# Transform and two MLPs on one core: batch 1's first stage, half of the first weight fold and the second MLP's weight splits in the start-up slots, tiles of one batch

## The chip, the cores and the metric

One NeuronCore of a Trainium2 chip runs the whole program. The metric is the device time of one execution in microseconds. The core's engines work side by side and meet in semaphores: TensorE (PE in the profile), VectorE (DVE), ScalarE (ACT), GpSimd (POOL) and SyncE (SP), which here only issues DMAs and waits.

## What is computed

The input `x` is 2 batches of 3008 rows and 256 columns, all in float32. A discrete Fourier transform runs over the rows and over the columns, of which the real part is kept; its 6016 rows then go through two MLPs:

```python
X = np.fft.fft(x, axis=1)
X = np.fft.fft(X, axis=2)
x = X.real.astype(np.float32).reshape(B * S, D)
# first MLP: w_in (256 x 2048), w_out (2048 x 256)
h = x @ w_in
g = np.where(h >= 1, h, np.where(h <= -1, 0.0, (h + 1) ** 2 / 4.0))
y = g @ w_out
# second MLP: its own w_in, w_out
h2 = y @ w_in2
g2 = np.maximum(0.01 * h2, h2)
out = g2 @ w_out2
```

## The kernel before

3008 = 47 x 64. The row transform is done in two stages. Stage 1 sums over the 47 (`f_raw`, a 94 x 96 matrix that holds both batches) in 16 chunks of 4 of the 64 columns; each chunk's result goes through `s1` to the DRAM tensor `scratch`. Stage 2 reads `z` back from there, and sums over the 64 with twiddle factors (`tw`). The column transform isn't done at all: it is folded into the first MLP's input weights (`fold_w`), as an even half `w1e`, an odd half `w1o`, and `w1m`, the alternating sums of each weight row, for column 128. VectorE and ScalarE prepare x for that by adding and subtracting mirrored columns (`fold_x`, `edge`).

All large products run as three products of a high and a low part (`_hi`, `_lo`, type fp32r): the high part is a ScalarE cast, the low part a subtraction on VectorE or GpSimd. Stage 1, stage 2 and the folds are plain f32 products.

**Stages.** First comes a start phase: 16 chunks (`stage1`), and behind the first three of every four one part of the fold of a quarter of the weights (`fold_w(t, kind)`, kinds 0 to 2; kind 0 is 8 products of one column for `w1m`). Then `stage2(0)`, `stage2(1)` make the first tile. Then 192 units follow: 12 tiles of 512 result rows (2 of the 24 row frequencies, both batches, each with its mirror image, 4 x 128 rows) times 16 blocks of 128 hidden columns. The work is a pipeline over slots g = 0, 1, 2, ..., written by hand in every engine's `slot(g, j)`. In slot g TensorE does `hidden2(g - 19)`, `sum1(g - 3)`, `sum2(g - 20)` and `hidden1(g)`, the four products of a unit in the two MLPs; up to slot 19 `hidden1` stands ahead of `sum1`. VectorE does in slot g, in this order: `e_full` of unit g - 1 (waits for `hidden1`), the maximum `top` of unit g - 2 (waits for ScalarE's `a`), `g_lo` of unit g - 3 (waits for ScalarE's `g_hi`), two `h` of unit g - 1, `maximum` of unit g - 19, and the product `h` of unit g - 2, here called *mul*. Slots 0 to 18 hold no second MLP: they are the **fill slots**. `LOOP0` slots are written out, the rest is in a hardware loop of 16 slots an iteration.

The second MLP's weights are loaded (`load_w2`), and split by ScalarE (`split_w2`) and GpSimd (`split_w2_lo`), as 8 jobs of 128 x 1024: jobs 0 and 1 stand ahead of slot 0, the others in slots 2, 5, ..., 17. ScalarE's order has job 0 ahead of the first tile's `split_x1`. In the last tile one of the four groups of 128 rows has no use, since the mirror image of frequency 0 is itself, and `cols2` leaves it out: `hidden2` has 384 columns there and `sum2` three groups.

All DMAs are issued by SyncE, in one order. Lines of this kernel:

```python
LAG_B1, LAG_A2, LAG_B2 = 3, FB + 3, FB + 4        # L28: 3, 19, 20
return (g + 4) // 3 if g % 3 == 2 and g <= 17 else None     # w2_job
return ROWS if n // FB < TILES - 1 else ROWS - P            # cols2
```

## Time and profile before

| | |
|---|---|
| median of 3 runs | 1097.33 us (1096.41 to 1098.96) |
| the profiled execution's own time | 1096.07 us |
| its span, first to last instruction | 1094.3 us |
| mean granted TensorE clock | 0.976 |
| TensorE busy | 1047.5 us, 96% of the span |
| VectorE, ScalarE, GpSimd busy | 72%, 49%, 24% |
| moved by DMA | 36.92 MB |

The profiled execution is 1.26 us under the median. TensorE is busy nearly everywhere but its share is an average: in the first 170 us it is busy 142 us, at a clock that moves between its two levels, and behind that it has no gaps. In the chain of work that ended last TensorE holds 84% of the span, VectorE 6%.

In rows of the timeline the columns are: start in us from the span's start, duration in us, engine, line, operation, output<-inputs, shapes, count, and in brackets the idle time before it with what ended it. A matmul's duration overlaps the next one's, so TensorE's pace is read from the starts.

### The profile page before, as it was taken

Reading aid. Unit: us, or ns where it says so; the run is one execution under the profiler, and the core shown is the slowest. Engines: PE = TensorE matmul, PEld = TensorE weight load, DVE = VectorE, ACT = ScalarE, POOL = GpSimd, SP = SyncE. Lnnn points to the kernel's source line nnn. Section 1 sums busy time; section 2 is a strip of 40 time slices with the busy share of each in tenths; the row PEclk is TensorE's granted clock in tenths of the full one; section 3 lists DMA queues with packets and bytes.
Section 4 is the critical chain, followed back from the end, with each engine's and each line's share of the span. In section 5 each row is a group of like instructions: output and inputs, shape, how many; then the busy total and the mean of one; then the engine's idle time right before and its main releaser. Section 6 shows DMA issues by size and latency. Waiting matters only on the chain.

```text
span 1094.3 us, 18124 instructions
## 1 busy us (share of the span) xinstructions
PE 1047.5 (96%) x6072; PEld 896.3 (82%) x6072; DVE 784.9 (72%) x1454; ACT 533.0 (49%) x908; POOL 264.5 (24%) x204
## 2 busy tenths in 40 slices
PE   7967779999999999999999999999999999999998
PEld 3445458888888888888988888889888888888897
DVE  4517786787787777777787787787787787787742
ACT  3423344455454454454554554555455455454543
POOL 0002112222222222222222222222222222222243
PEclk9877979999999999999999999999999999999999
DMA  9943010001001001001001001001001001000000
GB/s 265 286 132 101 20 48 1 1 6 43 0 5 44 0 5 43 0 5 43 0 5 43 0 9 39 0 14 34 0 14 34 0 18 30 0 23 2 1 21 15
DMA packets 27597, 36.92 MB, mean 34 GB/s; under 512 B 2891, under 2 KB 18006, under 8 KB 27574
## 3 DMA queue, kind: packets, MB, share of 16 engines
q1 hardware_dynamic: 27574, 36.63, 11.7%
q8 instruction: 13, 0.21, 0.1%
q14 instruction: 10, 0.08, 0.0%
HBM read 24.15 MB, written 12.46 MB: 33 GB/s over the span
## 4 chain that ended last, share of the span: by engine, by line
PE 84%; DVE 6%; issue 4%; ACT 2%; POOL 2%; DMA 2%; SPq 0%; POOLq 0%; ACTq 0%
PE p_h L338 21%; PE p_y2a L338 12%; PE p_y2b L338 12%; PE p_eo L338 12%; PE p_y1a L338 12%; PE p_y1b L338 11%; DVE g_lo L730 2%; POOL g_lo L307 2%; DVE h L773 2%; PE p_se L338 1%; PE p_so L338 1%; ACT a L608 1%; DMA wraw<-w_in 1%; DVE h L767 0%; DVE h L753 0%
## 5 line engine op out<-in xcount | busy, mean ns | idle before, releaser
L307 POOL TENSOR_TENSOR g_lo<-g,g_hi 128x512 fp32r<-128x512 f32 (+1 forms) x192 | 244.7, 1274 | 691.1 <-DVE g_lo L730 669.2
L747 DVE SCALAR_TENSOR_TENSOR e_full<-xm,w1m,p_eo 128x256 f32<-128x256 f32 x183 | 87.8, 480 | 202.7 <-PE p_eo L338 202.6
L617 ACT ACTIVATE g<-p_h 128x512 f32<-128x512 f32 (+1 forms) x184 | 109.4, 595 | 222.0 <-PE p_h L338 220.8
L624 ACT CAST g_hi<-g 128x512 fp32r<-128x512 f32 (+1 forms) x192 | 117.8, 613 | 188.8 <-DVE g L736 183.8
L773 DVE SCALAR_TENSOR_TENSOR h<-a,h 128x512 f32<-128x512 f32 x192 | 170.1, 886 | 0.0
L601 ACT CAST g_hi<-h 128x512 fp32r<-128x512 f32 x192 | 119.3, 621 | 69.6 <-DVE h L773 67.4
L753 DVE TENSOR_TENSOR h<-h,a 128x512 f32<-128x512 f32 x192 | 132.7, 691 | 18.9 <-ACT a L608 17.7
L338 PE MATMUL p_h<-y_hi,wi_hi 128*128 128x512 f32 (+1 forms) x368 | 144.6, 393 | 0.8 <-ACT y_hi L649 0.8
L338 PE MATMUL p_h<-y_hi,wi_lo 128*128 128x512 f32 (+1 forms) x368 | 144.2, 392 | 0.0
L338 PE MATMUL p_h<-y_lo,wi_hi 128*128 128x512 f32 (+1 forms) x368 | 142.6, 393 | 0.0
L608 ACT ACTIVATE a<-h,half 128x512 f32<-128x512 f32 x192 | 138.5, 721 | 2.5 <-DVE h L767 2.5
L736 DVE TENSOR_TENSOR g<-p_h,g 128x512 f32<-128x512 f32 (+1 forms) x184 | 124.5, 677 | 15.1 <-ACT g L617 15.1
L730 DVE TENSOR_TENSOR g_lo<-h,g_hi 128x512 fp32r<-128x512 f32 x192 | 131.4, 684 | 0.7 <-ACT g_hi L601 0.7
L338 PE MATMUL p_y2a<-wo_hi,g_hi 128*128 128x256 f32 x384 | 99.7, 282 | 0.6 <-ACT g_hi L624 0.6
L338 PE MATMUL p_y2a<-wo_lo,g_hi 128*128 128x256 f32 x384 | 99.2, 280 | 0.0
L338 PE MATMUL p_y2b<-wo_hi,g_hi 128*128 128x256 f32 x368 | 96.1, 281 | 0.0
L338 PE MATMUL p_y2b<-wo_lo,g_hi 128*128 128x256 f32 x368 | 95.7, 282 | 0.0
L338 PE MATMUL p_y1a<-g_lo,wo_hi 128*128 128x512 f32 x192 | 79.4, 414 | 13.0 <-DVE g_lo L730 13.0
L338 PE MATMUL p_y1a<-g_hi,wo_hi 128*128 128x512 f32 x192 | 78.5, 409 | 9.7 <-ACT g_hi L601 9.7
L338 PEld LDWEIGHTS p_h<-y_hi,wi_lo 128*128 128x128 f32 x368 | 69.3, 188 | 15.1
L338 PE MATMUL p_y2a<-wo_hi,g_lo 128*128 128x256 f32 x384 | 80.2, 290 | 0.1
L338 PEld LDWEIGHTS p_y2a<-wo_hi,g_hi 128*128 128x128 f32 x384 | 72.0, 188 | 8.9 <-ACT g_hi L624 0.8
(109 smaller groups left out, 2150.4 us busy)
## 6 DMA issues: line engine op xcount, KB each, us to landing
stage_scratch<-s SPq DMA_DIRECT2D x32, 192.0 KB, 4.0
z<-stage_scratch SPq DMA_DIRECT2D x24, 256.0 KB, 3.1
x_raw<-x SPq DMA_DIRECT2D x16, 320.0 KB
out<-y_out SPq DMA_DIRECT2D x12, 256.0 KB, 2.0
out<-y_out SPq DMA_DIRECT2D x22, 128.0 KB, 2.3
wi_raw<-w_in SPq DMA_DIRECT2D x4, 512.0 KB, 6.6
wo_raw<-w_out SPq DMA_DIRECT2D x4, 512.0 KB, 6.1
wraw<-w_in SPq DMA_DIRECT2D x4, 512.0 KB, 6.2
```

What stands on the lines that cost most here:

```text
L307: nc.gpsimd.tensor_tensor(g2_lo[l2 % 2][:, 0:w], g2[l2 % 2][:, 0:w], f32(g2_hi[l2 % 2][:, 0:w]), ALU.subtract).then_inc(g2_lo_done, 1)
L338: return nc.tensor.matmul(ps, lhsT, rhs, start=start, stop=stop, skip_group_check=skip)
L601: nc.scalar.copy(g1_hi[l % 2][:], h1[l % 4][:]).then_inc(g1_hi_done, 1)
L608: nc.scalar.activation(a1[m % 2][:], h1[m % 4][:], ACT.Relu, bias=half[:], scale=0.5).then_inc(a1_done, 1)
L617: nc.scalar.mul(g2[n2 % 2][:, 0:w], h2_bank(n2)[:, 0:w], 0.01).then_inc(leak_done, 1)
L624: nc.scalar.copy(g2_hi[n2 % 2][:, 0:w], g2[n2 % 2][:, 0:w]).then_inc(g2_hi_done, 1)
L730: nc.vector.tensor_tensor(g1_lo[l % 2][:], h1[l % 4][:], f32(g1_hi[l % 2][:]), ALU.subtract).then_inc(g1_lo_done, 1)
L736: nc.vector.tensor_tensor(g2[n2 % 2][:, 0:w], h2_bank(n2)[:, 0:w], g2[n2 % 2][:, 0:w], ALU.max).then_inc(g2_done, 1)
L747: nc.vector.scalar_tensor_tensor(e_full[n % 2][:], xm[:], w1m[:, f:f + 1], eo_bank(n)[:, 0:PAIRS], ALU.mult, ALU.add).then_inc(e_done, 1)
L753: nc.vector.tensor_tensor(h1[m % 4][:], h1[m % 4][:], a1[m % 2][:], ALU.max).then_inc(top_done, 1)
L773: nc.vector.scalar_tensor_tensor(h1[m % 4][:], a1[m % 2][:], 1.0, h1[m % 4][:], ALU.min, ALU.mult).then_inc(g1_done, 1)
```

## The change

- **Stage 1 by batch.** `f_raw` now holds two halves of the 64 (each partition carries 32 columns), so one batch takes 8 chunks. Only batch 0's 8 chunks stand in the start phase. Batch 1's 8 chunks stand in the fill slots: `edge` and `fold_x` at the end of slots 2, 4, ..., 16 on ScalarE and VectorE, `stage1` at the end of slots 3, 5, ..., 17 on TensorE, `copy_stage1` first in slots 4, 6, ..., 18 on ScalarE.
- **Tiles of one batch.** A tile is 4 frequencies of one batch; tiles 0 to 5 are batch 0's. The last tile now leaves out 64 rows where it left out 128 (`cols2`), and `sum2` has four groups in it, the fourth with 64 rows. Tile 5 leaves out nothing.
- **Weight sums.** The odd half's first row is always zero, so its column of the transform matrix now makes the alternating sums. `fold_w(t)` has two kinds and no one-column products; ScalarE copies that row out (`m_row`) and it goes to `w1m` through DRAM (`store_m`, `load_m`), and a mask (`odd_mask`) clears it in the weights.
- **Fold.** Quarters 0 and 1 are folded behind chunk 7, quarters 2 and 3 in slots 0 and 1, the splits of `w_out1` in the start phase and in slots 2, 5 and 7.
- **Second MLP's splits.** Slots 16, 17, 19, 21, ..., 29, the low parts on VectorE instead of GpSimd, at the end of the slot; loads two jobs ahead.
- **ScalarE's order.** `upper` (`a`) now stands ahead of `split_g1` (`g_hi`) in every slot.
- **Output.** Four DMAs of 64 rows a tile instead of three. The first 37 slots are written out instead of 21.

The diff, cut:

```diff
-NCH = R1 // CH
+NCH = HALF // CH
 RING = 4
-ROUNDS = NCH // RING
+QUARTERS = 4
 TILES = K2H // 2
-PAIRS = 2 * BATCH * R1
+GROUPS = 4
+PAIRS = GROUPS * R1
 ROWS = 2 * PAIRS
 FB = FF // P
 CW = 2 * P + 1
...
-LOOP0 = LAG_B2 + 1
-LOOPS = TILES - 2
+LOOP0 = LAG_B2 + 1 + FB
+LOOPS = TILES - 3
+W2_SLOT = {16: 0, 17: 1, 19: 2, 21: 3, 23: 4, 25: 5, 27: 6, 29: 7}
...
+        def batch1_chunk(g, first):
+            k = g - first
+            return NCH + k // 2 if k % 2 == 0 and 0 <= k < 2 * NCH else None
...
-            return ROWS if n // FB < TILES - 1 else ROWS - P
+            return ROWS if n // FB < TILES - 1 else ROWS - R1
...
+            for c in range(NCH):
+                store_stage1(c)
+            store_m(0)
             for b in range(RING):
...
             for q in range(2):
-                sp.dma_start(tw[q][:], twid[:, q * P:(q + 1) * P]).then_inc(t_in[q], 16)
-            for b in range(RING):
-                sp.wait_ge(s1_out[b], 32 * ROUNDS)
-            load_z(0, 0, first=True)
-            load_z(1, 1, first=True)
+                load_z(q, q)
+            load_m(0)
+            store_m(1)
+            load_wi(2)
+            load_wi(3)
+            for c in range(NCH, NCH + 2):
+                load_x(c)
+            load_m(1)
+            for t in range(1, QUARTERS):
+                load_wo(t)
+            for c in range(NCH + 2, NCH + RING):
+                load_x(c)
...
+            def slot(g, j, bt):
+                if g in (1, 3):
+                    t = 2 + g // 2
+                    store_m(t)
+                c = batch1_chunk(g, 3)
+                if c is not None and c + RING < 2 * NCH:
+                    load_x(c + RING)
+                c = batch1_chunk(g, 4)
+                if c is not None:
+                    store_stage1(c)
+                if g in (2, 4):
+                    load_m(1 + g // 2)
+                if g in (8, 10):
+                    load_w2(g // 2 - 4)
+                if w2_job(g - 1) is not None and w2_job(g - 1) + 2 < 8:
+                    load_w2(w2_job(g - 1) + 2)
...
-            def split_w2_lo(job):
-                pool.wait_ge(w2_hi_done, job + 1)
-                nc.gpsimd.tensor_tensor(w2_part(job, False), w2_raw(job), f32(w2_part(job, True)),
-                                        ALU.subtract).then_inc(w2_lo_done, 1)
-            split_w2_lo(0)
-            split_w2_lo(1)
...
+            def fold_w(t):
...
+                for kind in range(2):
+                    cols = slice(kind * P, (kind + 1) * P)
                     for k in range(2):
-                        last = mm(p_fold[kind][:], c_raw[:, k, cols], wi_raw[:, k, t * 512:(t + 1) * 512], start=(k == 0),
-                                  stop=(k == 1))
...
-                    if b < 3:
-                        fold_w(j, b)
+                        last = mm(p_fold[t][kind][:], c_raw[:, k, cols], wi_raw[:, k, t * 512:(t + 1) * 512],
+                                  start=(k == 0), stop=(k == 1))
+                    last.then_inc(fold_done, 1)
             pe.wait_ge(f_in, 16)
-            for j in range(ROUNDS):
-                round_(j)
+            for c in range(NCH):
+                stage1(c)
+            fold_w(0)
+            fold_w(1)
...
-                               for r in range(cols2(n2) // P)]
+                               for r in range(4)]
+                    if cols2(n2) < ROWS:
+                        groups2[3] = (p_y2[1][0:R1, D:2 * D], slice(3 * P, cols2(n2)), 3)
+                    if n2 < FB and f % 4 == 0:
+                        pe.wait_ge(w2_lo_done, f // 2 + 2)
+                    if n2 == 0:
+                        pe.wait_ge(s1_copied, 2 * NCH)
...
@@ -514,6 +568,13 @@
                 for stage in ([hidden2, hidden1, sum1, next_tile] if g <= LAG_A2 else
                               [hidden2, sum1, sum2, next_tile, hidden1]):
                     stage(g, j)
+                if g < 2:
+                    fold_w(2 + g)
+                c = batch1_chunk(g, 3)
+                if c is not None:
+                    if c == NCH:
+                        pe.wait_ge(fold_lo, 2 * QUARTERS)
+                    stage1(c)
...
+            def copy_stage1(c):
+                b = s1_buf(c)
...
+            def fold_out(t):
+                act.wait_ge(fold_done, 2 * t + 1)
+                nc.scalar.copy(quarter(w1e_hi, t), folded(t, 0)).then_inc(fold_hi, 1)
+                act.wait_ge(fold_done, 2 * t + 2)
+                nc.scalar.mul(quarter(w1o_hi, t), folded(t, 1), odd_mask).then_inc(fold_hi, 1)
+                if t > 0:
+                    act.wait_ge(m_out, 16 * t)
+                nc.scalar.copy(m_row[:], p_fold[t][1][0:1, :]).then_inc(m_done, 1)
...
                 m, l, n2 = g - 2, g - LAG_B1, g - LAG_A2
+                if batch1_chunk(g, 4) is not None:
+                    copy_stage1(batch1_chunk(g, 4))
+                if 0 <= m < UNITS:
+                    upper(m, j)
                 if 0 <= l < UNITS:
                     split_g1(l, j)
                 if g % FB == 0 and 0 < g < UNITS:
                     split_x1(g // FB + j, False)
-                if 0 <= m < UNITS:
...
                 if 0 <= n2 < UNITS:
                     split_g2(n2, j)
+                if batch1_chunk(g, 2) is not None:
+                    edge(batch1_chunk(g, 2))
+                if g < 2:
+                    fold_out(2 + g)
+                if g in (2, 5, 7):
+                    split_wo(1 + g // 3)
                 if w2_job(g) is not None:
                     split_w2(w2_job(g))
...
+            def split_w2(job):
+                dve.wait_ge(w2_hi_done, job + 1)
+                nc.vector.tensor_tensor(w2_part(job, False), w2_raw(job), f32(w2_part(job, True)),
+                                        ALU.subtract).then_inc(w2_lo_done, 1)
...
+                if batch1_chunk(g, 2) is not None:
+                    fold_x(batch1_chunk(g, 2))
+                if g < 2:
+                    fold_out(2 + g)
+                if g in (2, 5, 7):
+                    split_wo(1 + g // 3)
+                if w2_job(g) is not None:
+                    split_w2(w2_job(g))
```

How the orders change, at three places. ScalarE in fill slots 5 and 6, before (the last row of slot 4 first; `a<-h` is `upper`, `g_hi<-h` is `split_g1`):

```order
L608 ACTIVATE a_0<-h_2,half 128x512
L601 CAST g_hi<-h_2 128x512
L608 ACTIVATE a_1<-h_3,half 128x512
L591 CAST wi_hi<-wraw 128x2x512
L601 CAST g_hi<-h_3 128x512
L608 ACTIVATE a_0<-h_0,half 128x512
```

and now, from `upper` of slot 5 on (`s<-p_y2` is `copy_stage1`, the first work of slot 6):

```order
L660 ACTIVATE a_1<-h_3,half 128x512
L653 CAST g_hi<-h_2 128x512
L598 CAST wo_hi<-wo_raw 128x1024
L606 COPY s_1<-p_y2a 96x512
L606 COPY s_1<-p_y2b 96x512
L660 ACTIVATE a_0<-h_0,half 128x512
L653 CAST g_hi<-h_3 128x512
L594 COPY x_eo<-x_raw 94x8
```

`upper` moved ahead of `g_hi`, and in the even slots two copies of a chunk stand ahead of both. TensorE at the end of slot 5 and the start of slot 6, before:

```order
L338 MATMUL p_y1a<-g_lo,wo_hi 128x512
L338 MATMUL p_y1b<-g_lo,wo_hi 128x512
L338 MATMUL p_eo<-xe_hi,w1e_hi 128x256
```

and now:

```order
L392 MATMUL p_y1a<-g_lo,wo_hi 128x512
L392 MATMUL p_y1b<-g_lo,wo_hi 128x512
L392 MATMUL p_y2a<-x_eo,f_raw 96x512
L392 MATMUL p_y2b<-x_eo,f_raw 96x512
L392 MATMUL p_eo<-xe_hi,w1e_hi 128x256
```

The two products of `stage1` (f32, 512 columns) moved in behind the last product of `sum1`, which waits for VectorE's `g_lo`. SyncE from the last store of stage 1 on, before:

```order
L196 DMA stage_scratch<-s_3 48x4x256 x2
L239 DMA tw<-twid 128x128 x2
L234 DMA z<-stage_scratch 128x512 x2
L209 DMA wraw<-w_in 128x2x512 x4
```

and now, from the last of batch 0's stores on:

```order
L228 DMA stage_scratch<-s_3 96x1024
L246 DMA alternating_sums<-m_row 1x512
L257 DMA z<-stage_scratch 128x2x256 x2
L250 DMA w1m<-alternating_sums 128x4
L246 DMA alternating_sums<-m_row 1x512
L232 DMA wi_raw<-w_in 128x2x512 x2
L220 DMA x_raw<-x 80x1024
```

The store of the first weight sums moved in ahead of the two loads of `z`; the loads of the second MLP's weights are gone from here.

## Rows read from the trace of the kernel before

**Rows 1.** Busy time by stretch: PE, PEld, DVE, ACT, POOL (count), PEclk, DMA share, GB/s.
```profile
0.00:30.00 30.00, 23.21 (x63) 11.93 (x64) 15.31 (x25) 10.73 (x23) 0.20 (x4) 0.98 0.93 265
100.00:140.00 40.00, 28.68 (x124) 19.41 (x124) 31.72 (x55) 14.26 (x22) 8.11 (x4) 0.91 0.09 27
140.00:164.00 24.00, 17.64 (x56) 12.65 (x57) 19.77 (x37) 10.75 (x19) 2.39 (x1) 0.68 0.16 55
200.00:300.00 100.00, 99.59 (x614) 88.56 (x613) 75.47 (x142) 50.82 (x87) 24.66 (x19) 1.00 0.05 14
```

**Rows 2.** The chain that ended last, first 80 us: start, us, what.
```profile
8.78 1.71 PE p_y1b L338 x2
...
65.37 0.87 PE p_y2b L338 x2
66.27 1.07 ACT s L544 x2
...
67.72 3.10 DMA stage_scratch<-s
```

**Rows 3.** Timeline, start phase: VectorE on x and a weight split, stage 2, first `hidden1`.
```profile
5.36 0.68 DVE L674 TENSOR_TENSOR x_eo<-x_raw 94x508 f32<-94x508 f32 x1 [4.48 <-DMA x_raw<-x]
...
16.87 1.22 DVE L692 TENSOR_TENSOR wo_lo<-wo_raw,wo_hi 128x1024 fp32r<-128x1024 f32 x1
...
73.74 1.09 PE L338 MATMUL p_se<-tw,z 128*128 128x64 f32 x4 [7.51 <-DMA z<-stage_scratch]
...
80.04 0.58 PE L338 MATMUL p_eo<-xe_hi,w1e_hi 128*128 128x256 f32 x1 [0.84 <-ACT xo_hi L587]
```

**Rows 4.** Timeline, one fill slot of 3.9 us.
```profile
118.56 0.72 ACT L608 ACTIVATE a<-h,half 128x512 f32<-128x512 f32 x1
...
119.31 0.69 DVE L753 TENSOR_TENSOR h<-h,a 128x512 f32<-128x512 f32 x1 [0.92 <-ACT a L608]
...
119.92 0.69 DVE L730 TENSOR_TENSOR g_lo<-h,g_hi 128x512 fp32r<-128x512 f32 x1
...
120.66 0.50 PE L338 MATMUL p_y1a<-g_lo,wo_hi 128*128 128x512 f32 x1 [0.76 <-DVE g_lo L730]
...
121.19 0.69 DVE L773 SCALAR_TENSOR_TENSOR h<-a,h 128x512 f32<-128x512 f32 x1
...
121.79 0.47 DVE L747 SCALAR_TENSOR_TENSOR e_full<-xm,w1m,p_eo 128x256 f32<-128x256 f32 x1
...
121.91 0.62 ACT L601 CAST g_hi<-h 128x512 fp32r<-128x512 f32 x1 [2.62 <-DVE h L773]
...
122.43 0.72 ACT L608 ACTIVATE a<-h,half 128x512 f32<-128x512 f32 x1
```

**Rows 5.** Timeline, fill slots of 5.4 us, with GpSimd at work beside VectorE.
```profile
111.04 2.55 POOL L321 TENSOR_TENSOR wo_lo<-wraw,wo_hi 128x1024 fp32r<-128x1024 f32 x1 [10.57 <-ACT wo_hi L591]
...
111.93 2.21 DVE L773 SCALAR_TENSOR_TENSOR h<-a,h 128x512 f32<-128x512 f32 x1
...
141.09 0.50 PE L338 MATMUL p_y1a<-g_hi,wo_hi 128*128 128x512 f32 x1 [1.82 <-ACT g_hi L601]
```

**Rows 6.** Timeline, VectorE: first instruction of slots 19 and 21.
```profile
159.60 0.47 DVE L747 SCALAR_TENSOR_TENSOR e_full<-xm,w1m,p_eo 128x256 f32<-128x256 f32 x1
...
170.93 0.48 DVE L747 SCALAR_TENSOR_TENSOR e_full<-xm,w1m,p_eo 128x256 f32<-128x256 f32 x1 [1.61 <-PE p_eo L338]
```

**Rows 7.** Timeline, last tile: VectorE 12 units apart, TensorE, the last stores.
```profile
1060.45 0.56 DVE L736 TENSOR_TENSOR g<-p_eo,g 128x384 f32<-128x384 f32 x1 [1.74 <-ACT g L617]
...
1086.48 0.33 PE L338 MATMUL p_eo<-y_hi,wi_lo 128*128 128x384 f32 x1
...
1086.66 0.28 PE L338 MATMUL p_y2a<-wo_hi,g_hi 128*128 128x256 f32 x1
...
1087.38 0.56 DVE L736 TENSOR_TENSOR g<-p_eo,g 128x384 f32<-128x384 f32 x1 [1.74 <-ACT g L617]
...
1090.90 0.34 SPq L267 DMA_DIRECT2D out<-y_out  x1
```

More of the change, by code:

```diff
@@ L213, in _, with load_z, load_tw @@
+            z_v = scratch.rearrange("(g p) d -> p g d", p=P)
+            tw_v = twid.rearrange("p (g c) -> p g c", c=P)
+            def load_z(m, q):
+                sp.dma_start(z[q][:], z_v[:, bass.ds(m * 2, 2), :]).then_inc(z_in[q], 16)
+            def load_tw(m, q):
+                sp.dma_start(tw[q][:], tw_v[:, bass.ds(m * 2, 2), :]).then_inc(t_in[q], 16)
+            for c in range(RING):
+                load_x(c)
             sp.dma_start(c_raw[:], coltf.rearrange("(k p) c -> p k c", p=P)).then_inc(c_in, 16)
@@ L275, in slot @@
-            def slot(g, j):
-                if w2_job(g) is not None:
-                    load_w2(w2_job(g))
+                for q in range(2):
+                    n = 1 if q == 1 and isinstance(tile, int) and tile % (TILES // 2) == TILES // 2 - 1 else 2
+                    sp.dma_start(out_v[bt * R1:(bt + 1) * R1, bass.ds((mir + 2 * q) * D, n * D)],
+                                 y_out[q * R1:(q + 1) * R1, 2:2 + n, :].rearrange("p r d -> p (r d)")).then_inc(y_written, 16)
+            def slot(g, j, bt):
[14 more added lines that the diff above has]
+                    load_w2(w2_job(g - 1) + 2)
@@ L543, in copy_stage1 @@
                 for a in range(2):
-                    last = nc.scalar.copy(s1[b][:, a, :], (p_y1 if b % 2 == 0 else p_y2)[a][0:96, :])
+                    last = nc.scalar.copy(s1[b][:, a, :], (p_y1 if c < NCH and c % 2 == 0 else p_y2)[a][0:96, :])
                 last.then_inc(s1_copied, 1)
-            def fold_out(t, kind):
-                act.wait_ge(fold_done, 3 * t + (kind + 1))
-                nc.scalar.copy([w1e_hi, w1o_hi][kind - 1][:, bass.ds(t * 512, 512)],
-                               p_fold[kind][:]).then_inc(fold_hi, 1)
@@ L574, in copy_r @@
+            edge(0)
+            edge(1)
+            for c in range(NCH):
+                if c + 2 < NCH:
+                    edge(c + 2)
+                copy_stage1(c)
+            fold_out(0)
+            split_wo(0)
+            fold_out(1)
             def copy_r(tile):
@@ L716, in split_x1 @@
+            for c in range(NCH):
+                fold_x(c)
+            fold_out(0)
+            split_wo(0)
+            fold_out(1)
             def split_x1(tile):
```

344 lines of the change are left out of this document (153 added, 191 removed).

## The prediction

> **What bounds the kernel now.** I read the busy time by stretch first. From 200 us on TensorE is the bound: 99.59 of 100 us busy at granted clock 1.00 [rows 1]. The time in which it is not lies ahead of some 170 us, so everything the change can win lies there, and I read the rest as three lengths: start phase, fill slots, last tile.
>
> *Start phase.* TensorE works through 16 chunks and four folds until 66.24, copies and a store follow (3.10 us), stage 2 begins at 73.74 and `hidden1(0)` at 80.04 [rows 2, 3]. DMA is nearly full in it: share 0.93 at 265 GB/s over the first 30 us [rows 1].
>
> *Fill slots.* TensorE is busy 28.68 of 40 us, VectorE 31.72 [rows 1]. Neither is full: a slot is a loop of handoffs. From *mul* (121.19) to ScalarE's `g_hi` 0.72, from there to `a` 0.52 (behind it in ScalarE's order), from `a` to `top` 0.75, from `top` to `g_lo` 0.61, from there to *mul* 1.27: 3.87 us round [rows 4]. `hidden2(0)` follows in slot 19; VectorE enters slot 19 at 159.60, slot 21 at 170.93 [rows 6]. Behind that a slot is TensorE's 4.9 us whatever happens on the others. So the sum needs only one date, when VectorE enters slot 21, and the length of the last tile.
>
> **Start phase, new.** Chunks: TensorE still starts at about 6.8 us, two products a chunk (the profile shows each as two pieces), each 0.87 us at the high level of the clock (2.4 GHz) and 1.71 at the low one (1.2 GHz) [rows 2]. VectorE needs 2 x 0.61 us a chunk. The data of chunk 7 has 3.9 MB ahead of it, at 265 GB/s 15 us, so landed by some 18 us. Two chunks at the low clock, then six at 1.74: chunk 7 ends at 23 to 26 us. But the stores share the DMA with all else that is queued: x 3.1, constants and one weight quarter 0.8, two more quarters 1.05, `tw` 0.26 and the stores 3.15, together 8.35 MB; at 265 GB/s they end at 31.5 us [rows 1]. I take 30.5 for the last store. Folds 0 and 1 (8 products of 0.87, 7 us) run on TensorE meanwhile, to 30 or 33 us, and `store_m(0)`, which SyncE now has ahead of the loads of `z`, waits for ScalarE's copy of fold 0 at about 28: hidden by the stores, by 2 us or so. `z` lands 2.8 us behind its issue (issued behind 70.9, used at 73.74), at 33.5. From stage 2 to `hidden1(0)` it is 6.3 us in the old kernel, at the low clock [rows 3]; without the wait for the second MLP's job 0 and with the same clock about 5.5: `hidden1(0)` at **39 us**, 41 earlier than now.
>
> Slots 0 to 2: folds 2 and 3 (3.5 us each at the high clock) stand between `hidden1(0)`, `hidden1(1)` and `hidden1(2)`, so fold 3 ends near 50. ScalarE's third row copy waits for a DMA that is queued behind some 4 MB of x and weights (35 us + 15 = 50), then 0.6; VectorE's last low part ends at 51.8, then `top`, `h`, *mul*, `fold_x` and a split of 1.22 us [rows 3]: VectorE enters slot 3 at **56.5**.
>
> **Fill slots, new: a pair of slots.** Odd slot, counted from VectorE's `e_full` = 0: `e_full` 0.47, `top` 0.61, `g_lo` to *mul* 1.27, *mul* 0.60, sum 2.95 [rows 4]. Nothing waits in it, since `a` now comes ahead of `g_hi` and was made in the slot before; that is what the new order wins, 3.9 to 2.95. But TensorE's chunk goes behind the last products of `sum1`: `g_lo` starts at 1.04, TensorE follows 0.74 later [rows 4], two products 0.6 us, chunk 1.74 and 0.2 to the end: the even slot's copy starts at 4.3. Two copies 1.07 [rows 2], `a` at 5.3, `top` at 5.3 + 0.75 = 6.1, where VectorE stood ready at 3.4. This is the new wait, 2.6 us in each of 8 even slots; the high part `g_hi` comes at 6.0 and costs nothing more. Then `top` 0.61, `g_lo` to *mul* 1.27, *mul* 0.60, `fold_x` 1.21: **9.8 us a pair**, against 8.8 as now (two slots of 3.9, every third 5.4 [rows 5]).
>
> From slot 3 to slot 17 seven pairs, 68.3; the second tile's stage 2 in slot 11, 0.9; in slot 16 `split_x1` behind the copy, 2.0, and weight job 0, 1.2: slot 17 at 128.9. Splits in slots 5, 7, 17 lie in the 2.6 us. Slot 18 ends with the two `y_lo`, slot 19 begins at 139, slot 21 9.9 us later (11.3 now, of which 1.6 are a low clock): **148.9 against 170.93, 22.0 us earlier**.
>
> **The clock.** A product of 256 columns takes 0.12 us [rows 7], so a slot's six of 256 and six of 512 take 2.1; that is 54% of 3.9 us, and 60% of a new pair (2 x 2.1 + 1.74 in 9.8). The stretch 100 to 140, mostly slots of 3.9, has granted clock 0.91 [rows 1]. But the clock fell behind a slot of 5.4 us with a gap of 1.82 us (141.09 [rows 5]), and 140 to 164 has 0.68 [rows 1]. The new pair has one gap of 1.8 us as well, behind denser work. At the low level the chunk and the two products ahead of it take 2.15 us more, all on the chain. I take two of the eight pairs low: **+4.3**.
>
> **Behind slot 21.** Six weight jobs of 1.22 us (VectorE) in every second slot from 19 to 29: VectorE has 75.47 of 100 us [rows 1], so 1.2 free a slot and 2.4 in two: hidden but for slips, **+1.5** (bounds 0 and 7.3, all six exposed).
>
> Here a rule speaks against the change. *Mul* took 2.21 us instead of 0.69 where GpSimd's split ran beside it [rows 4, 5]; that price leaves the fill slots with the move of the splits, and is in the 9.8. The Trainium skill, page SBUF — State Buffer, section "Who interferes with whom", says that a VectorE instruction with two SBUF inputs contends with a GpSimd instruction that reads SBUF, and that the later one waits. By that rule, the trace agrees, the six late jobs, which read two SBUF tensors, could each wait for GpSimd's `g_lo`.
>
> **Last tile.** It has 16 units. Now 12 units take 1087.38 - 1060.45, 2.24 us each [rows 7]. `hidden2`: six products, 0.18 us apart at 384 columns (1086.48, 1086.66), 1.05; at 448 columns 1.05 x 448/384 = 1.23. `sum2`: nine of 0.12 us, now twelve: 1.42, if a product with 64 rows held costs as much as one with 128, since 256 columns stream in both. That is 2.65, and it also covers today's 0.13 of waiting. 16 x 0.41 = 6.5, and one more DMA issue (0.34 [rows 7]) and a wider copy: **+7.0**. If 64 held rows went at half price it were 4.2.
>
> **Sum.** Profiled time 1096.07 - 22.0 + 4.3 + 1.5 + 7.0 = 1086.9. The median of the runs stands 1.26 above the profiled execution: **1088**.
>
> **Rivals.**
> *R1, the clock stays high.* Against it speaks the 1.8 us gap, for it the 60%. 1088 - 4.3 = 1084; with a DMA start 3 us quicker (share 0.93 at 30 us holds 1 KB pieces of `scratch`, which become 4 KB) 1081.
> *R2, slower: the low clock through the fill.* Place: from stage 2 to slot 21. TensorE is half as fast in chunks, folds and sums: 8 x 2.15 = 17.2 instead of 4.3, folds 2 and 3 another 3.5 beyond what I gave, slots 19 and 20 another 1.6: 1088 + 18 = 1106. It decides from about six low pairs of eight with low folds (1100). For it: 0.68 over 24 us, in the stretch with the same kind of gaps.
> *R3, half of that.* Four or five pairs low, 1093 to 1098; also what comes out if the late jobs hit GpSimd each time (6 x 1.22 = 7.3 instead of 1.5).
> *R4, it doesn't start early.* SyncE is in one order, and `z` waits behind `store_m(0)`. If ScalarE's copies of fold 0 are late (low clock in the fold: 3.5 us more), `z` slips by 2 to 4 us: 1091.
>
> **Chances.** Forecast with R4 (1084 to 1092) 0.48, R1 (1078 to 1084) 0.18, R3 0.20, R2 0.14. Of R3 a bit over half lies within 0.2% of 1097.3 (1095.1 to 1099.5, about what a measurement of this kernel can tell from no change). Faster 0.76, same 0.12, slower 0.12. The range leaves out the low end of R1 and the worse half of R2: 1078 to 1101.
>
> **What would show it.** `hidden1(0)` at 39 (36 to 42) us; the copy of a chunk on ScalarE ahead of `a`, and VectorE idle 2.6 us ahead of `top` in every second fill slot; pairs 9.8 us apart, or 12 where the granted clock is half; `e_full` of slot 21 at 149; the last tile's units 2.65 us apart. Wrong would be: pairs under 9 us (then the chunk's place hurts less than worked out), slots 19 to 30 longer than 5 us, or `z` later than 37 us.

## The result, and the profile after

| | before | after |
|---|---|---|
| median of 4 runs, us | 1097.78 (1096.41 to 1098.96) | 1086.13 (1084.99 to 1086.28) |
| span of the profiled execution, us | 1094.3 | 1084.4 |
| mean granted clock of TensorE | 0.976 | 0.995 |

The ratio is 0.9892, with an interval of 0.9875 to 0.9909: 1.1% faster, 11.6 us, against the forecast of 1088. The total was met; the road to it was another one, in the start phase and behind it.

The chain that ended last, of the kernel after (start, us, what), answers to [rows 2] and to the stage 2 row of [rows 3]:

```profile
6.97 1.99 PE p_y1a L392 x2
8.96 1.71 PE p_y1b L392 x2
...
32.85 1.71 PE p_y2b L392 x2
34.56 2.24 PE p_se L392 x4
36.80 1.72 PE p_so L392 x4
...
43.02 0.63 PE p_se L392 x4
...
52.84 6.80 DMA alternating_sums<-m_row
59.66 0.58 ACT m_row L616
```

All 16 products of stage 1 take 1.71 us, the price of the low clock level (1.2 GHz); the price falls to the high level's (0.43 us for one 512-column product of the fold, 1.72 for four) only inside the first fold. Then one DMA of 2 KB holds the chain for 6.80 us.

Busy time by stretch, in the columns of [rows 1]:

```profile
0.00:30.00 30.00, 23.03 (x27) 7.76 (x28) 10.30 (x17) 8.82 (x21) 0.20 (x4) 1.00 0.84 243
...
128.00:132.00 4.00, 1.09 (x4) 0.62 (x3) 0.93 (x3) 3.69 (x8) 0.00 (x0) 0.88 0.41 118
132.00:136.00 4.00, 4.00 (x18) 3.54 (x19) 4.00 (x8) 2.27 (x4) 0.00 (x0) 0.69 0.07 14
200.00:300.00 100.00, 98.78 (x604) 87.48 (x602) 77.59 (x147) 49.52 (x87) 25.87 (x20) 1.00 0.07 17
```

The column reads 1.00 in the first 30 us, although each product there has the length of the low level. The trace's record of the granted clock begins only at 35.5 us, inside the first fold, with the rise to the high level, and the column counts time without a record as 1.00. So it is in every trace here: the record of the kernel before begins at 18.8 us, inside its first fold too. Ahead of that the durations tell the level, and the means 0.976 and 0.995 of the table, which count unequal stretches without a record as full, can't be set against each other. The record is low from 59.4 to 66.2 us, and from there to 200 us in one place only, slot 16.

A pair of fill slots, VectorE's timeline (start, length, instruction, idle time before it), in place of [rows 4]:

```profile
84.80 0.47 DVE L798 SCALAR_TENSOR_TENSOR e_full<-xm,w1m,p_eo 128x256 f32<-128x256 f32 x1
...
87.66 1.22 DVE L751 TENSOR_TENSOR wo_lo<-wo_raw,wo_hi 128x1024 fp32r<-128x1024 f32 x1
88.79 0.47 DVE L798 SCALAR_TENSOR_TENSOR e_full<-xm,w1m,p_h 128x256 f32<-128x256 f32 x1
90.73 0.69 DVE L804 TENSOR_TENSOR h<-h,a 128x512 f32<-128x512 f32 x1 [1.47 <-ACT a L660]
...
94.40 0.47 DVE L798 SCALAR_TENSOR_TENSOR e_full<-xm,w1m,p_eo 128x256 f32<-128x256 f32 x1
```

And ScalarE's timeline in the same pair:

```profile
89.02 0.58 ACT L606 COPY s<-p_y2a 96x512 f32<-96x512 f32 x1 [3.71 <-PE p_y2b L392]
89.50 0.58 ACT L606 COPY s<-p_y2b 96x512 f32<-96x512 f32 x1
89.98 0.73 ACT L660 ACTIVATE a<-h,half 128x512 f32<-128x512 f32 x1
```

84.80 to 94.40 is 9.60 us a pair (9.8 was predicted). The odd slot runs without a gap. In the even one VectorE waits for `a`, which stands behind the two copies, and these wait for TensorE's chunk. Here the wait is 1.47 us, because the split of `wo_raw` (1.14 from start to start) lies in it; without it it is 2.61. VectorE's `e_full` opens slot 3 at 65.59, slot 17 at 136.54 and slot 21 at 156.87, where [rows 6] have 170.93.

The last tile, VectorE's timeline, against [rows 7]:

```profile
1041.84 0.62 DVE L785 TENSOR_TENSOR g<-p_h,g 128x448 f32<-128x448 f32 x1 [2.06 <-ACT g L669]
...
1076.08 0.62 DVE L785 TENSOR_TENSOR g<-p_eo,g 128x448 f32<-128x448 f32 x1 [2.01 <-ACT g L669]
```

These two rows are 13 units apart: 34.24 us, 2.63 each (2.24 before).

**The balance of the two spans**, which differ by 9.9 us: slot 21 begins 14.1 earlier; slots with a late weight job cost 2.1; the last tile costs 7.3; and 5.2 more are won in the full slots between, of which the prediction knew nothing. A full slot (from one `hidden2` to the next, mean of 108) took 4.930 us before and takes 4.897. It shows in the mean length of the products of `hidden2` between 300 and 900 us (grouped by shape; busy us, then mean ns of one). Before:

```profile
L338 PE MATMUL p_h<-y_hi,wi_hi 128*128 128x512 f32 x236 | 93.0, 394 | 0.0
```

After:

```profile
L392 PE MATMUL p_h<-y_hi,wi_hi 128*128 128x512 f32 x238 | 92.6, 389 | 0.0
```

The records overlap; from start to start they stand 0.2320 us apart before and 0.2275 after. Six a slot make 0.027 of the 0.033 us.

### The profile page after: what moved, and what is told of

The parts are those of the page before. It is cut to its first block, busy times and chain, and to the rows that moved or that the text cites. A ratio compares the mean times of both kernels' runs of the same rounds, so it can differ in the third digit from the quotient of the medians.

```text
span 1084.4 us, 17823 instructions
## 1 busy us (share of the span) xinstructions
PE 1031.7 (95%) x6056; PEld 886.0 (82%) x6056; DVE 780.8 (72%) x1458; ACT 518.0 (48%) x912; POOL 246.4 (23%) x196
## 4 chain that ended last, share of the span: by engine, by line
PE 86%; DVE 8%; issue 3%; ACT 2%; DMA 1%; SPq 0%; ACTq 0%; DVEq 0%
PE p_h L392 21%; PE p_y2a L392 14%; PE p_y2b L392 14%; PE p_eo L392 12%; PE p_y1a L392 12%; PE p_y1b L392 12%; DVE h L804 2%; DVE g_lo L779 2%; PE p_so L392 1%; PE p_se L392 1%; DMA alternating_sums<-m_row 1%; DVE e_full L798 1%; DVE x_eo L737 1%; ACT a L660 0%; DVE xo_lo L768 0%
## 5 line engine op out<-in xcount | busy, mean ns | idle before, releaser
L822 DVE SCALAR_TENSOR_TENSOR h<-a,h 128x512 f32<-128x512 f32 x192 | 161.2, 840 | 0.0
L653 ACT CAST g_hi<-h 128x512 fp32r<-128x512 f32 x192 | 116.0, 604 | 0.0
L392 PE MATMUL p_y2b<-wo_lo,g_hi 128*128 128x256 f32 (+1 forms) x384 | 99.9, 281 | 0.0
L392 PE MATMUL p_y2b<-wo_hi,g_hi 128*128 128x256 f32 (+1 forms) x384 | 99.8, 282 | 0.0
L392 PEld LDWEIGHTS p_y2a<-wo_lo,g_hi 128*128 128x128 f32 x384 | 72.3, 188 | 8.0
```

Source lines behind the costliest of these rows:

```text
L392: return nc.tensor.matmul(ps, lhsT, rhs, start=start, stop=stop, skip_group_check=skip)
L653: nc.scalar.copy(g1_hi[l % 2][:], h1[l % 4][:]).then_inc(g1_hi_done, 1)
L822: nc.vector.scalar_tensor_tensor(h1[m % 4][:], a1[m % 2][:], 1.0, h1[m % 4][:], ALU.min, ALU.mult).then_inc(g1_done, 1)
```

## The experiments

Each is compared with runs of the kernel before on the same chip, whose medians lay between 1096.9 and 1098.1; the ratios are to these. Differences to the changed kernel are against its 1086.1, often across chips, and so hold only to about 1 us. Times inside a run are those of its one profiled execution.

**1. The fold of the first quarter of `w_in` (`fold_w(0)`) ahead of most of stage 1.** The changed kernel, with

```
-            fold_w(0)
+                if c == 2:
+                    fold_w(0)
```

inside the loop over the chunks.

> The changed kernel with fold_w(0) on TensorE behind chunk 2 instead of behind chunk 7; no work added or removed. Theory A (products of stage 1 alone, 94 rows by 96 columns, leave TensorE at its low clock; the fold's products of 128 by 128 raise it): stage 1's products stay at 1.71 us up to the fold at about 17 us, then 0.86; TensorE ends the start phase at 32 to 34 us instead of 42, z is used at 35 to 37 instead of 43, and the time falls by 5 to 8 us against the changed kernel, to 1078 to 1081. Rival B (the clock rises some fixed time after the first product or is held down by the DMA traffic of the first 30 us, whatever runs): products stay at 1.71 us behind the fold as well, same time, 1086. Rival C (it rises with the fold and falls again in the five chunks behind it): 2 to 4 us.

1081.7 us (1079.31 to 1085.25), ratio 0.9861 [0.9835, 0.9886]. TensorE's timeline:

```profile
15.37 1.91 PE L392 MATMUL p_y1b<-x_eo,f_raw 94*96 94x512 f32 x2
17.08 3.40 PE L392 MATMUL p_se<-wi_raw,c_raw 128*128 128x512 f32 x4
20.32 1.88 PE L392 MATMUL p_so<-wi_raw,c_raw 128*128 128x512 f32 x4
22.04 1.02 PE L392 MATMUL p_y2a<-x_eo,f_raw 94*96 94x512 f32 x2
...
37.85 1.09 PE L392 MATMUL p_se<-tw,z 128*128 128x64 f32 x4 [3.64 <-DMA z<-stage_scratch]
```

The products of stage 1 ahead of the fold start 1.71 apart, those behind it 0.86, to the last. So the fold lifts the clock, stage 1 by itself does not (27 us of it in the changed kernel did not), and once lifted it holds through ten of its products. What it is in the fold that does it (its weights are 128 x 128, those of stage 1 are 94 x 96) no run separates. Of the 8.5 us that these save, 4.4 arrive: the fold itself took a microsecond more here (3.24 us for its first four products, 2.28 in the changed kernel), z is used 5.2 us earlier, and TensorE now idles 3.64 for it with the clock low behind it, so that slot 1 opens only 1.4 us earlier. Slot 3 opens 4.7 us earlier, since the loads behind z are issued 6.6 us earlier and ScalarE's last row copy no longer waits (run 6 shows the row). The trace of before held this already: there a fold stands between the chunks (timeline of TensorE):

```profile
15.35 1.91 PE L338 MATMUL p_y2b<-x_eo,f_raw 94*96 94x512 f32 x2
17.05 2.73 PE L338 MATMUL p_eo<-wi_raw,c_raw 128*128 128x512 f32 x4
19.62 1.02 PE L338 MATMUL p_y1a<-x_eo,f_raw 94*96 94x512 f32 x2
...
26.49 1.84 PE L338 MATMUL p_se<-c_raw,wi_raw 128*128 128x1 f32 x16
28.20 1.23 PE L338 MATMUL p_y2a<-x_eo,f_raw 94*96 94x512 f32 x2
29.22 1.91 PE L338 MATMUL p_y2b<-x_eo,f_raw 94*96 94x512 f32 x2
```

The clock rises in the fold, and falls again behind the 16 one-column products of the old weight sums (the record is low from 29.0 to 32.4 us).

**2. ScalarE's old order in the changed kernel**: `g_hi` ahead of `a` again.

```
-                if 0 <= m < UNITS:
-                    upper(m, j)
 ...
+                if 0 <= m < UNITS:
+                    upper(m, j)
```

> The changed kernel with ScalarE's old order, split_g1 and split_x1 ahead of upper, in every slot. Theory A (the new order takes the way mul, g_hi, a, top out of every fill slot, and is also what made a full slot 4.895 instead of 4.926 us): an odd fill slot 3.87 instead of 2.95, an even one 0.5 to 0.6 longer, 16 slots: +11 to +12; full slots back at 4.926, +5: 1101 to 1103, slower than before. Rival B (the full slots' 0.03 us come from elsewhere, as the loop's code or the move of work from GpSimd): +11 only, 1097.

1092.3 us (1090.84 to 1094.83), ratio 0.9955 [0.9943, 0.9968]: 6 us slower than the change. In an even slot VectorE waits for `a` 0.5 us longer, 3.12 against 2.61 in slot 4 (timeline of VectorE):

```profile
67.96 0.47 DVE L798 SCALAR_TENSOR_TENSOR e_full<-xm,w1m,p_h 128x256 f32<-128x256 f32 x1
71.55 0.69 DVE L804 TENSOR_TENSOR h<-h,a 128x512 f32<-128x512 f32 x1 [3.12 <-ACT a L660]
```

Only slot 10 waits 3.65, behind a stretch in which TensorE has the low clock. The odd slots stay at 2.86 us, which is why it costs less than expected: while VectorE waits in the even slot, ScalarE gets far enough ahead to have the next `a` ready in either order. Slot 21 comes 3.0 us later than in the changed kernel, and the rest of the difference comes behind it. Full slots keep the products of `hidden2` 0.228 us apart, so the order is not what quickened these; but a full slot takes 4.914 us where the changed kernel's takes 4.897, most of the difference in the products of `sum2`. So the order has a part in the full slots too, of some 0.017 us each in this kernel; in the kernel before (run 3) it is 0.003.

The clock fell three times in slots 4 to 9 of this run, for 3.4 us each, although TensorE had no gap over 0.97 us there; the changed kernel held with gaps of 1.58. Busy time by stretch:

```profile
84.00:88.00 4.00, 3.86 (x14) 2.84 (x13) 4.00 (x9) 2.18 (x3) 0.00 (x0) 0.68 0.40 109
```

The length of the longest gap does not tell which pair falls.

**3. The new ScalarE order alone, in the kernel before** (the same few lines moved the other way).

> The kernel before with nothing changed but ScalarE's order, upper ahead of split_g1. Theory A: 12 fill slots of 3.87 us fall to about 3.0, the 5 with a weight split by about 0.9 too, together -13 to -15; full slots 4.895, -5: 1078 to 1080, thus faster than the whole change. Rival B (in the kernel before the slots are held by something else too, GpSimd's splits or the half clock, and the full slots don't move): -5 to -8, 1090 to 1093.

1082.5 us (1081.31 to 1084.11), ratio 0.9866 [0.985, 0.9883]. This one part gives more than the whole change. VectorE's timeline, one fill slot:

```profile
98.72 0.47 DVE L747 SCALAR_TENSOR_TENSOR e_full<-xm,w1m,p_h 128x256 f32<-128x256 f32 x1
99.11 0.68 DVE L753 TENSOR_TENSOR h<-h,a 128x512 f32<-128x512 f32 x1
...
101.58 0.47 DVE L747 SCALAR_TENSOR_TENSOR e_full<-xm,w1m,p_eo 128x256 f32<-128x256 f32 x1
```

2.86 us instead of 3.87 and no gap left on VectorE; slot 21 at 157.60. All else in the change, an earlier start of the fill by 33 us included, puts slot 21 at 156.87, and then pays 7.3 for the last tile and 2.1 for the late jobs, against 5.2 won in the full slots: about 3.6 us the worse together (medians of 1086.1 and 1082.5).

**4. The copy of the chunk behind `a` and `g_hi`**, in the changed kernel.

```
-                if batch1_chunk(g, 4) is not None:
-                    copy_stage1(batch1_chunk(g, 4))
 ...
+                if batch1_chunk(g, 4) is not None:
+                    copy_stage1(batch1_chunk(g, 4))
```

> The changed kernel with copy_stage1 on ScalarE behind upper and split_g1 in the even fill slots instead of ahead of them. Theory A (the wait of 2.6 us in every even slot is VectorE waiting for a, which waits for two copies, which wait for TensorE's chunk): the wait goes, a pair of slots falls from 9.6 to 7.2 to 7.6 us, eight pairs: -16 to -19, to 1067 to 1070. Rival B (the chunk itself holds the pair: the next slot's sum1 and hidden1 stand behind it on TensorE, and with less idle time a pair can't fall below 8.5): -8, 1078.

1069.4 us (1068.23 to 1069.79), ratio 0.9742 [0.9726, 0.9758]. VectorE's timeline:

```profile
82.75 1.22 DVE L751 TENSOR_TENSOR wo_lo<-wo_raw,wo_hi 128x1024 fp32r<-128x1024 f32 x1
83.89 0.47 DVE L798 SCALAR_TENSOR_TENSOR e_full<-xm,w1m,p_h 128x256 f32<-128x256 f32 x1
84.28 0.68 DVE L804 TENSOR_TENSOR h<-h,a 128x512 f32<-128x512 f32 x1
...
87.95 0.47 DVE L798 SCALAR_TENSOR_TENSOR e_full<-xm,w1m,p_eo 128x256 f32<-128x256 f32 x1
```

The wait is gone from the even slots up to 14 (in slot 16 VectorE still waits 2.54 us, there for `xo_hi`); a pair is 79.90 to 87.95, 8.05 us, all of it VectorE's own work (2 x 2.86, the split 1.14, two halves of `fold_x` 1.20). That is 16.7 us off the changed kernel: the wait that the prediction named cost more than the change won. Against run 3 it is 13.1 us: with the copy out of the way, the rest of the change is worth that much more than the order alone.

**5. Two `m_row` buffers**, in the changed kernel.

```
-        m_row = sb("m_row", [1, 512], F32)
+        m_row = sb("m_row", [1, 2, 512], F32)
 ...
-                if t > 0:
-                    act.wait_ge(m_out, 16 * t)
+                if t > 1:
+                    act.wait_ge(m_out, 16 * (t - 1))
```

> The changed kernel with one edit: the buffer m_row, out of which the row of weight sums is stored, is doubled, so that ScalarE's fourth copy no longer waits until the third store has landed (in the trace of after the transfer of alternating_sums for m ran from 52.84 to 59.64 us, ScalarE idled 3.17 us at its m_row line, VectorE 4.90 us until 60.34 and TensorE 6.32 us until 62.80). Theory A, that this one buffer holds up the last fold: the three waits shrink by about 3.2 us, slot 3 begins at about 62.4 us instead of 65.59, the granted clock no longer falls there, and the time is 1082 to 1083.5 us against 1086.1. Rival B, that the z row and the batches of stage 2 are bound by the transfers themselves, so that the wait moves to another one: slot 3 stays within 1 us of 65.59 and the time within 1085 to 1087.

1086.8 us (1085.65 to 1087.42), ratio 0.9907 [0.989, 0.9923]: nothing won. The wait of 3.2 us is gone where expected (ScalarE copies the last row at 57.43 instead of 59.66, though this execution was a microsecond late by then, the first four products of its first fold having taken 3.22 us instead of 2.28), and slot 3 opens at 63.34 instead of 65.59. But the granted clock is low longer, 13.7 us from 61.4 on instead of 6.8 from 59.4 on. The changed kernel, by stretch:

```profile
64.00:68.00 4.00, 2.88 (x10) 1.85 (x9) 4.00 (x8) 0.01 (x1) 0.00 (x0) 0.72 0.34 96
68.00:72.00 4.00, 2.48 (x11) 1.23 (x9) 1.39 (x3) 2.19 (x5) 0.00 (x0) 1.00 0.08 26
```

With two rows:

```profile
64.00:68.00 4.00, 2.93 (x5) 1.55 (x6) 2.67 (x6) 0.00 (x0) 0.00 (x0) 0.50 0.20 67
68.00:72.00 4.00, 3.00 (x9) 1.62 (x8) 0.54 (x1) 2.26 (x5) 0.00 (x0) 0.50 0.10 31
```

And so the chunk that slot 4 waits for is slow (TensorE's timeline; in the changed kernel its two products start 0.86 us apart):

```profile
66.09 1.91 PE L392 MATMUL p_y2a<-x_eo,f_raw 94*96 94x512 f32 x2
67.79 1.92 PE L392 MATMUL p_y2b<-x_eo,f_raw 94*96 94x512 f32 x2
```

Slot 4 takes 8.93 us instead of 6.75, slot 5 begins at 75.12 against 75.20. Slot 20 takes another 0.9 more, which is the microsecond by which the span is longer. Rival B foresaw the time for a wrong reason: no transfer took the place of the wait, the clock did.

**6. Edits 1, 4 and 5 together.**

> The changed kernel with three edits at once: the fold of wo(0) behind chunk 2 (measured alone: 1081.7 us, slot 3 at 60.92), two m_row buffers, and the copy of batch 1's chunk behind the slot's upper and split_g1 (measured alone: 1069.4 us, slot 17 to 3 in 55.1 us instead of 71.0). If the three act at three places that do not touch (the start, the last fold, the even fill slots), the gains add: 1086.1 - 4.4 - 3.3 - 16.7 = 1061.7, range 1060 to 1063.5. Rival: the first two both shorten the same wait for the last fold, so that only the larger counts: 1086.1 - 4.4 - 16.7 = 1065, and ScalarE's wait at m_row is already gone with the early fold alone.

1061.8 us (1061.39 to 1064.59), ratio 0.9688 [0.967, 0.9706], 24 us faster than the changed kernel and the expected sum to 0.1 us (the "fold of wo(0)" in that text is that of `w_in`). But the sum counts 3.3 us for the two rows, and the traces don't show them. Already in run 1, with one row buffer, ScalarE no longer waits for it (timeline of ScalarE in run 1):

```profile
54.42 0.69 ACT L614 ACTIVATE w1o_hi<-p_y2b,c_raw 128x512 fp32r<-128x512 f32 x1 [1.13 <-PE p_y2b L392]
55.01 0.56 ACT L617 COPY m_row<-p_y2b 1x512 f32<-1x512 f32 x1
```

From slot 1 to slot 3 both runs take 8.7 us, the changed kernel 12.0. That is what the rival expected, which gave 1065 us. The other 3 us come from elsewhere in the profiled executions: run 6 had its high clock sooner in the first fold (TensorE's timeline; the next products start 1.98 us behind these, 3.24 in run 1),

```profile
17.27 2.14 PE L392 MATMUL p_se<-wi_raw,c_raw 128*128 128x512 f32 x4
```

used z a microsecond earlier and still had the high clock for the start of stage 2, so that slot 3 opens at 58.63 instead of 60.92, and its slot 20 takes 4.64 us where run 4's takes 5.52. Run 1's own executions lie 6 us apart, so part of this is chance. The time met the sum, the reason for it did not hold. Whether the second row buffer does anything in this set is not shown: the set without it was not run.

**7. The first fold one chunk earlier still.**

> The kernel with the three edits (1061.8 us), with the first fold one chunk earlier still: behind chunk 1 instead of chunk 2. In the three-edit kernel three chunks pass at the low clock, 1.71 us a group where it is 0.86 at the high one. Theory A, that the fold raises the clock wherever it stands: two chunks pass at the low clock, the third at the high one saves 2 x 0.85 = 1.7 us of TensorE, and if c_raw and wi_raw have landed by 13.7 us the time is 1060 to 1061. Rival B, that the columns of the weights land too late for it or the rounds of x bind: TensorE idles ahead of the fold, chunk 3 starts no earlier, and the time is 1061.5 to 1063.

1062.9 us (1062.06 to 1063.77), ratio 0.968 [0.9664, 0.9696]. The same within the spread, against run 6. Two more products of stage 1 run at 0.86, but the fold's first four take 2.84 us instead of 1.98, so that chunk 7 ends only 0.6 us earlier (28.9 for 29.6), and TensorE idles 3.91 us for z (3.73 in run 6). z is used 0.46 us earlier, but stage 2 has the low clock nearly throughout, and slot 3 opens 1.2 us later. The time lies in B's range, but not for B's reason: TensorE doesn't idle ahead of the fold, and chunk 3 starts 0.8 us earlier; the gain is lost in the fold and in stage 2, to the clock.

**8. The late weight splits on GpSimd** instead of VectorE.

```
+            def split_w2_lo(job):
+                pool.wait_ge(w2_hi_done, job + 1)
+                nc.gpsimd.tensor_tensor(w2_part(job, False), w2_raw(job), f32(w2_part(job, True)),
+                                        ALU.subtract).then_inc(w2_lo_done, 1)
```

> The changed kernel with the low parts of the late weight splits (24 jobs, every second slot of the second stage) taken from VectorE (1.22 us each there) to GpSimd, at the end of its slot. In the rows of before, a subtraction of GpSimd beside VectorE's mul goes with 2.21 us for VectorE's 448 or 384 columns instead of about 0.6. Theory A, that the two engines slow each other when they work side by side: in slots with a job the g_lo subtractions wait behind the longer GpSimd operation and VectorE's operations lengthen to about 2.2 us where they meet it; a slot with a job takes 6.1 to 6.7 us instead of 5.73, the time is 1092 to 1098. Rival B, that VectorE was the engine in demand and GpSimd has room: a slot with a job falls to about 4.9 us and the following one stays at 4.9, 1084 to 1086.

(There are 8 such jobs in all, in slots 16, 17 and every second one from 19 to 29; the 24 in this text is a slip.) 1097.0 us (1095.27 to 1100.81), ratio 1.0006 [0.9993, 1.0019]: the whole gain of the change is gone. The two engines, GpSimd first:

```profile
168.75 2.40 POOL L375 TENSOR_TENSOR wo_lo<-wraw,wo_hi 128x1024 fp32r<-128x1024 f32 x1 [1.57 <-ACT wo_hi L652]
```

```profile
169.41 2.29 DVE L806 TENSOR_TENSOR h<-h,a 128x512 f32<-128x512 f32 x1
```

VectorE's `top` takes 2.29 us beside it instead of 0.69, and that slot 6.25. Two slots take 11.14 against 10.36 in the changed kernel, where the split on VectorE takes 1.23 us and never longer. From slot 15 to slot 31 the two kernels part by 7.5 us; 3.3 more had come before, 1.1 by slot 3 and the rest in slot 4, as in run 5, by a chunk at the low clock. These 3.3 lie ahead of the first moved job, and in slot 16 the clock is low for 6.8 us, in the changed kernel for 3.4: not all of the 10.8 us is the price of the jobs.

**9 to 12. Where the 5 us of the full slots come from.** The changed kernel lays its buffers out differently in SBUF: y1, the g2 buffers and `y_out` stand ahead of the second-stage weights, and 11,648 bytes more a partition lie ahead of all of these. Four runs of the kernel *before* with only places altered. The first, in the changed kernel's order:

> The kernel before with nothing changed but the order in which its buffers are laid out in SBUF: y1_hi, y1_lo, the g2 buffers and y_out stand ahead of the second-stage weights, as they do in the changed kernel. It tests the part of the gain that the prediction did not have: a full slot took 4.926 us before and 4.895 us after, and within it the products of hidden2 stand 0.232 us apart before and 0.2275 us after, those of sum1 0.233 in both. Theory A, that the place of the operands in SBUF sets the 0.0045 us: the products of hidden2 stand 0.2275 us apart, a full slot takes 4.895 us, and over some 170 slots the time falls by 5 us, to 1092 to 1093. Rival B, that it comes from the tiles of one batch or the code around them: 4.926 us, and 1097 to 1098.5 us.

1097.2 us (1094.93 to 1098.73), ratio 0.9998 [0.9988, 1.0008]: nothing. The second has the same order, and

```
+        pad0 = sb("pad0", [P, 256], F32)
         xe_hi, xe_lo = sb("xe_hi", [P, PAIRS], F32R), sb("xe_lo", [P, PAIRS], F32R)
 ...
         half = sb("half", [P, 1], F32)
+        pad1 = sb("pad1", [P, 2656], F32)
```

> The kernel before with its buffers at the very places in SBUF that they have in the changed kernel: in the order of the run before this one (y1, g2, y_out ahead of the second-stage weights, which moved y1 by exactly 64 KB and changed nothing: 1097.2 us, a full slot still 4.93 us) and now also with two unused buffers of 1024 and 10,624 bytes a partition ahead of them. Theory A, that the place sets the spacing of the products of hidden2, and that a shift by 64 KB did not change what matters of it: full slots of 4.895 us, products of hidden2 0.2275 us apart, 1092 to 1093 us. Rival B, that SBUF places have no part in it: 4.926 us, 1096.5 to 1098.5 us; then the tiles of one batch, or the code around them, are left as the cause.

1093.6 us (1089.8 to 1095.23), ratio 0.9962 [0.9948, 0.9976]: 4.6 us faster, by two buffers that nobody uses on top of an order that alone did nothing. The products of `hidden2`, grouped as above:

```profile
L340 PE MATMUL p_h<-y_hi,wi_hi 128*128 128x512 f32 x238 | 92.6, 389 | 0.0
```

394 has become 389, to the nanosecond the changed kernel's. They start 0.228 us apart, and a full slot takes 4.908, so 0.022 of the changed kernel's 0.033 us are here. The third is the kernel before with one unused buffer of 11,648 bytes between the weights and y1; it leaves the weights where they were and moves y1 and what follows it:

> The kernel before with one unused buffer of 11,648 bytes a partition behind the second-stage weights, so that these stay where they are and y1, g1, g2 and the other buffers behind them move up by that much. The run that put every buffer where the changed kernel has it gave a full slot of 4.89 us and 1093.6 us; the run that moved y1 by 64 KB and the second-stage weights by 24 KB, with nothing ahead of them, gave 4.93 us and 1097.2 us. Theory A, that the place of y1 (what streams through TensorE in hidden2) sets the spacing of its products: 0.2275 us, 4.89 us a slot, 1092.5 to 1094.5 us. Rival B, that the place of the weights wi2 does: 0.232 us, 4.93 us, 1096.5 to 1098.5 us.

1096.2 us (1095.5 to 1097.28), ratio 0.9996 [0.9984, 1.0008]; 0.232 apart. The fourth has run 9's order and an unused buffer of 11,648 bytes between `y_out` and the weights; it moves the weights to the changed kernel's place and leaves y1 where it made no difference:

> The kernel before with y1, g2 and y_out ahead of the second-stage weights (an order that alone changed nothing: 1097.2 us) and an unused buffer of 11,648 bytes a partition between them and wi2: so wi2 and wo2 stand where the changed kernel has them, and y1 stays at the place that changed nothing. Theory A, that the place of the weights wi2, which are loaded into TensorE in hidden2, sets the spacing of its products: 0.2275 us, a full slot of 4.89 us, 1092 to 1094.5 us. Rival B, that it takes the places of weights and y1 together: 0.232 us, 4.93 us, 1096 to 1098.5 us.

1095.3 us (1093.74 to 1097.33), ratio 0.9981 [0.997, 0.9991]; 0.233 apart, a full slot 4.923:

```profile
L339 PE MATMUL p_h<-y_hi,wi_hi 128*128 128x512 f32 x237 | 93.4, 394 | 0.0
```

So the place of buffers in SBUF is the cause of the quicker products: run 10 changes nothing else. Which buffers it takes is less sure. Neither the shift of the weights (run 12) nor that of y1 (run 11) quickens `hidden2` alone, so it may take both; but run 10 also moved `xe`, `xo` and `xm` by 1024 bytes, which the last two did not, and that part was not run apart, and run 11's y1 stands 64 KB from its place in run 10. Which property of the addresses counts stays open. The 1.8 us of the last run come from elsewhere; where from stays open too.

## Why the prediction was right, and where its steps were wrong

**Start phase: `hidden1(0)` 7.8 us late, the largest miss.** The step "two chunks at the low clock, then six at 1.74" failed. All eight passed at the low level, chunk 7 ended at 34.6 us instead of 23 to 26, z was used at 43.0 instead of 33.5, and `hidden1(0)` came at 46.8 instead of 39 (stage 2 ran at the high clock and took 3.7 us for the 5.5 that were priced at the low one). The step took the clock to rise on its own while TensorE ran without a gap. What stood ahead of each rise here, in run 1 and in the rows of before shown with it, was a fold; no rise came inside stage 1. Rival R4's ordering is there too: SyncE issued the last store of stage 1 at 35.69, `store_m(0)` at 39.72 and z right behind it at 40.12. A store lands in about 3.1 us, so the row sum cost z an estimated 1.3 of it. "z later than 37 us" had been named as a sign of a wrong prediction, and it was one: of this step.

**Slots 0 to 2: mechanism right, 1.3 us longer.** ScalarE's row copy waits for a DMA "queued behind some 4 MB", as worked out, and its wait is on the chain with 6.80 us. From `hidden1(0)` to slot 3 it took 18.8 us where 17.5 were forecast, so slot 3 opened 9.1 us late.

**Fill slots: right.** The wait of 2.6 us ahead of `top` is 2.61, the pair 9.60 for 9.8, odd slots 2.86 for 2.95, slot 3 to 17 in 70.95 us for 72.4 without the clock. Run 4 takes the named cause away and the wait with it. What I did not see is how cheap it was to avoid: two moved lines, 16.7 us.

**The clock in the fill: over-priced.** Two low pairs (+4.3) were expected. Only slot 16, with a gap of 2.91 us on TensorE, dropped to 0.88 and 0.69. The pairs, whose longest gap is 1.58 us, held. So R2 and R3 did not come about. It was close: the same chunk does go low in slot 4 in runs 5 and 8, and in run 2 three stretches among the pairs do, with shorter gaps. What decides it is not shown, so that the pairs held is in part luck.

**Slot 21** began at 156.87 for 153.2 (148.9 + 4.3): 9.1 late from the start phase, 5.7 back from pairs and clock, 0.3 late behind slot 17.

**Late jobs: +2.1 for +1.5.** A slot with a job takes 5.73 us and the next 4.63, 10.36 for two, 0.57 more than two full slots. The timeline of VectorE shows why, the split waits 0.98 us for ScalarE and `e_full` starts behind it:

```profile
161.45 1.23 DVE L756 TENSOR_TENSOR wo_lo<-wraw,wo_hi 128x1024 fp32r<-128x1024 f32 x1 [0.98 <-ACT wo_hi L645]
162.60 0.47 DVE L798 SCALAR_TENSOR_TENSOR e_full<-xm,w1m,p_eo 128x256 f32<-128x256 f32 x1
```

GpSimd's `g_lo` of these slots begin at 164.35 and later, so it is idle while the split runs. A meeting, in which a VectorE instruction of 0.69 us takes 2.2 to 2.3, is seen in run 8 and in [rows 5]. The Trainium skill, page SBUF — State Buffer, section "Who interferes with whom", has VectorE instructions with two SBUF inputs contend with a GpSimd instruction that reads SBUF. By that rule, the trace agrees: run 8 shows it (2.29 us for 0.69), while the six late jobs of the changed kernel never met the case.

**Last tile: right.** +7.3 for +7.0. Products with 64 held rows stand 0.12 us apart like those with 128, so the half price of 4.2 is out.

**Full slots: a term that was put at nothing, −5.2 us.** "Behind that a slot is TensorE's 4.9 us whatever happens" took the length of TensorE's own work as untouched by the change. It was not: the buffers moved, and with them the product spacing (run 10: 0.022 of the 0.033 us a slot). A part goes with ScalarE's new order, which the prediction priced in the fill slots alone (run 2: a full slot takes 0.017 us more without it).

**The sum.** Against the span: 3.7 late at slot 21, 0.6 for the jobs, 0.3 for the last tile, 5.2 won in the full slots, so 0.6 lower than forecast, and the median did not stand 1.26 above the profiled execution this time. A miss of 9.1 us late stood against misses of 5.7 and 5.2 us early, and the clock was under-priced in the start phase and over-priced in the fill. That they cancel is luck: the forecast number was good, but not by its steps.

## What to carry to other kernels

Before work is moved into a slot, list on each in-order engine what stands behind it there, and put the moved step behind whatever the bound engine waits for: two lines of order on ScalarE were worth 15 us alone in the kernel before. The large restructuring with them was worth less than they alone, until the chunk's copy was moved behind `a`: that was worth 17 us, and the restructuring then 13 more than the order alone, the gain of the full slots among them. Read the clock from the length of a known product and from what ran ahead of each rise and fall, since the granted clock's column reads 1.00 where the trace has no record of it. When a set of edits meets its expected sum, look in the traces whether each part is there (run 6). And when a loop's time changes by half a per cent with the same instructions in it, compare the buffers' places before looking for a cause in the schedule.
